# TensorE's memory product behind the large score run, DVE's low part of the feature map behind the last rows' maxima

**Trace summary.** How to read it: one execution, slowest core, us unless ns; L and a number is a source line. 1 busy time by engine, 2 the same in 40 slices (tenths; PEclk the granted TensorE clock), 3 DMA queues, 4 the chain that set the end, 5 groups by cost and what they waited for, 6 DMA issues and landing times.

```text
span 1057.4 us, 18762 instructions
## 1 busy us (share of the span) xinstructions
PE 1035.1 (98%) x6162; PEld 965.0 (91%) x6162; DVE 558.5 (53%) x1233; ACT 571.4 (54%) x1280; POOL 447.3 (42%) x434
## 2 busy tenths in 40 slices
PE   7999999998899999999999999999999999999998
PEld 5888888887899999999999999999999988888886
DVE  6888888888985444444553434346223342222221
ACT  5888888897655344443633334376555743223331
POOL 7777878897665043250623302073431840000000
PEclk9999999999999999999999999999999999999999
DMA  6322232220112312215153432134444454344442
GB/s 172 71 55 54 65 69 53 53 46 23 48 63 93 115 58 100 93 61 197 67 155 96 131 91 90 44 120 140 165 159 156 161 189 133 103 126 127 126 127 66
DMA packets 128051, 107.33 MB, mean 102 GB/s; under 512 B 66672, under 2 KB 121968, under 8 KB 127856
## 3 DMA queue, kind: packets, MB, share of 16 engines
q1 hardware_dynamic: 124336, 101.49, 31.6%
q10 hardware_dynamic: 3648, 4.98, 1.4%
HBM read 68.69 MB, written 37.75 MB: 101 GB/s over the span
## 4 chain that ended last, share of the span: by engine, by line
PE 87%; DVE 6%; issue 3%; POOL 1%; ACT 1%; DVEq 0%; DMA 0%; SPq 0%; POOLq 0%; ACTq 0%
PE psum L568 27%; PE psum L570 26%; PE psum L569 26%; PE psum L631 3%; PE psum L603 3%; DVE pT_l L939 2%; PE psum L544 2%; DVE xop L1029 1%; DVE prob L948 1%; POOL prob L1556 0%; DVE negmax L948 0%; DVE rowsum L959 0%; POOL phi_s L1524 0%; DMA beta_b<-in_beta_dram 0%; DVEq L945 0%
## 5 line engine op out<-in xcount | busy, mean ns | idle before, releaser
L568 PE MATMUL psum<-xop,wop 128*128 128x384 f32 x840 | 281.1, 335 | 4.7 <-ACT u L1350 2.9
L570 PE MATMUL psum<-xop,wop 128*128 128x384 f32 x840 | 280.6, 334 | 0.0
L569 PE MATMUL psum<-xop,wop 128*128 128x384 f32 x840 | 280.6, 334 | 0.0
L1035 DVE TENSOR_TENSOR hh<-hs,hh 128x384 fp32r<-128x384 f32 x168 | 111.6, 673 | 200.1 <-ACT hh L1344 199.8
L1344 ACT CAST hh<-hs 128x384 fp32r<-128x384 f32 x168 | 86.1, 513 | 211.8 <-PE psum L570 200.5
L568 PEld LDWEIGHTS psum<-xop,wop 128*128 128x128 f32 x840 | 157.7, 188 | 6.3 <-issue 6.3
L569 PEld LDWEIGHTS psum<-xop,wop 128*128 128x128 f32 x840 | 157.7, 188 | 0.0
L570 PEld LDWEIGHTS psum<-xop,wop 128*128 128x128 f32 x840 | 157.7, 188 | 0.0
L1580 POOL TENSOR_TENSOR wop<-wst,wop 128x512 fp32r<-128x512 f32 x60 | 80.5, 1362 | 89.4 <-ACT wop L1244 89.3
L568 PE MATMUL psum<-wo,hh 128*128 128x512 f32 x288 | 112.1, 389 | 0.0
L570 PE MATMUL psum<-wo,hh 128*128 128x512 f32 x288 | 112.1, 389 | 0.0
(11 more groups left out here) (156 smaller groups left out, 2052.0 us busy)
## 6 DMA issues: line engine op xcount, KB each, us to landing
hid<-v_ring SPq DMA_DIRECT2D x168, 192.0 KB, 1.9
hs<-hid SPq DMA_DIRECT2D x168, 192.0 KB, 2.4
wst<-in_moe_w_in_dram SPq DMA_DIRECT2D x10, 512.0 KB, 4.6
out_dram<-yo ACTq DMA_DIRECT2D x18, 256.0 KB, 3.1
q_in<-in_q_dram SPq DMA_DIRECT2D x32, 128.0 KB, 2.4
v_in<-in_v_dram SPq DMA_DIRECT2D x32, 128.0 KB, 2.2
wo_raw<-in_moe_w_out_dram SPq DMA_DIRECT2D x16, 256.0 KB, 3.4
k_in<-in_k_dram SPq DMA_DIRECT2D x30, 128.0 KB, 2.4
```

What stands on the lines that cost most here:

```text
L568: nc.tensor.matmul(dst, ah, bh, start=start, stop=False, skip_group_check=True)
L569: nc.tensor.matmul(dst, ah, bl, start=False, stop=False, skip_group_check=True)
L570: return nc.tensor.matmul(dst, al, bh, start=False, stop=stop, skip_group_check=True)
L1035: nc.vector.tensor_tensor(hh[:, slot, 1], hs[:, slot], hh[:, slot, 0], ALU.subtract).then_inc(hh_lo, 1)
```

**Starting point.**

| what | value |
|---|---|
| median of three runs | 1061.1 us |
| profiled execution, its own time | 1059.22 us |
| span of the profile | 1057.4 us |
| TensorE busy | 1035.1 us (98%) |
| weight loads busy | 965.0 us (91%) |
| DVE busy | 558.5 us (53%) |
| ACT busy | 571.4 us (54%) |
| POOL busy | 447.3 us (42%) |
| granted TensorE clock | 0.999 |

**Reference program.**

```python
scores = scale * np.matmul(q, k.transpose(0, 1, 3, 2))     # q: (4, 8, 576, 64)
a = softmax(np.where(causal, -1e9, scores))                # over the last axis
local = np.matmul(a, v)
q_p = np.where(q > 0, q, np.exp(q) - 1.0) + 1.0            # the feature map phi
mem_out = (q_p @ M_prev) / ((q_p * z_prev).sum(-1) + 1e-6)
x = g * mem_out + (1 - g) * local                          # g = sigmoid(beta)
x = silu(x @ w_gate) * (x @ w_val) @ w_out
h = x @ w_in
return h * sigmoid(1.702 * h) @ moe2_w_out
```

**Patch.** In each step of the pair loop, TensorE's memory product of the pair before is issued behind the 512-wide score run and behind the transposes of the next queries. On DVE the low part of the feature map is no longer the last operation of its pair; it is issued in the next step, behind the maximum of unit 0. For the last pair it stays where it was.

```diff
                 last_scores(m, par)
                 prob_transposes(n, old, 1)
                 prob_transposes(n, old, 2)
-                memory_part(n)
                 tile_scores(m, par, 3)
                 if not final:
                     tr_q(m + 1, old)
+                memory_part(n)
                 value_part(n, 0, 0)
...
                 max_unit(m, par, 0)
+                if not first:
+                    lo_phi(n)
                 lo(1)
                 lo(2)
                 make_norm(m, 0)
...
                 if not final:
                     make_phi(m + 1, 1 - par)
                 lo_p(m, 0)
-                lo_phi(m)
...
             pair(PAIRS - 1, 1, final=True)
+            lo_phi(PAIRS - 1)
```

**Forecast.** The prediction took TensorE and DVE taking turns over banks to bound the attention half, with DVE's later restart delaying TensorE's next scores. At 0.4 us, 15 pairs lose 6 us: 1061.1 + 6 = 1067 us, range 1063 to 1070 us.

**Effect.** The kernel now needs 0.51% more time.

The change makes the kernel slower: 1065.55 us (median of six runs, 1064.49 to 1066.89) against 1060.31 us before (median of six as well, 1059.22 to 1061.32), a ratio of 1.0051 with a 95% interval of 1.0038 to 1.0063. The instructions are the same in number, 18762; the span of the profiled execution went from 1057.4 to 1065.1 us.

A forecast was written before the change was run, and what follows sets the result against it.

The forecast's parts named there:

- DVE restarts later: Attention half: DVE must wait for the last rows' scores, restarting about 131.6 instead of 131.12, 0.48 us later.
- The loss per pair: Attention half: TensorE's next scores and everything behind them, DVE's later maxima included, move by 0.35 to 0.45 us per pair.
- slack put at 0.06 us: Between unit 2's maximum on DVE and TensorE's next scores: 0.25 us gap against 0.20 us release, about 0.06 us slack.
- The score run comes 0.9 us earlier, but DVE isn't waiting for it there.: TensorE's 512-wide scores come some 0.9 us earlier, but DVE is dense from 131.12 to 135.93, where unit 2's maximum ends.
- All pairs alike: Attention half: 15 pairs lose 0.4 us each, 6 us in all; nothing behind the half gives that back.
- The attention half, put at about 220 us: The span with 16 pairs, about 220 us, where TensorE and DVE take turns; one pair takes 15.22 us.
- The way to the other side: TensorE's small issue gaps close, DVE's late start is absorbed; 0.2 us gained per pair, near 1058 us; chance of faster 0.08.

**Why the prediction was right, and where its reasons were not.**

**The main cause.** The kernel lost 5.24 us because a pair of heads takes 15.46 instead of 15.22 us (2.9 us in all), and the last two pairs lose 1.05 and 1.35 us. Two waits grew out of the two moves, and each of them holds the longer period by itself. On TensorE the memory product had stood between the last rows' scores (unit 0) and the 512-wide scores; without it the scores come to their bank before DVE has taken the last rows' maximum out of it, and the weight loads wait 0.39 us for that maximum, which lengthens TensorE's chain by 0.23 us per pair. On DVE the low part of the feature map had filled the time until the last rows' scores were there; now DVE idles 0.48 us there, and the low part lies in a dense run of maxima behind it. With DVE's reduction shortened by 0.5 us the period stayed at 15.45 us; with 0.27 us taken off TensorE's product it stayed at 15.45 us; with both it fell to 15.19 us.

**DVE restarts later (predicted: 0.48 us, from 131.12 to about 131.6 on the clock of the trace before).** Right in kind and nearly in size. Counted from the end of the last rows' scores, DVE restarts 0.52 us later than before (0.17 us behind it instead of 0.35 us ahead), the maximum of unit 2, the second of the two 512-wide ones, ends 0.36 to 0.38 us later, and the run up to the maximum of unit 4 took 7.41 us (134.91 to 142.32) instead of 7.20 (131.47 to 138.67).

**The loss per pair (predicted: 0.35 to 0.45 us, taken as 0.4).** This term was too large: 0.22 us was measured. DVE's delay was carried over almost whole, less a slack put at 0.06 us (0.25 less 0.20) ahead of the 384-wide scores. That slack was larger: these scores began 0.25 us behind the end of unit 2's maximum before, 0.11 us after the change (139.73 to 139.84), and 0.05 us with TensorE's memory product shortened (137.95 to 138.00). And on DVE 0.19 us of the delay was swallowed where it used to wait for TensorE ahead of unit 3, the first 384-wide maximum, a wait that is gone after the change: 0.4 less 0.19 is close to 0.21, the difference of the two runs just given.

**"The score run comes 0.9 us earlier, but DVE isn't waiting for it there."** True of DVE, and the step that missed half of the cause. What the earlier scores themselves wait for was not asked. They start 1.09 us behind the end of the last rows' scores, not 0.93, since the maximum of unit 0 had to be done first. With the memory product moved alone, DVE's order as before, the period rose to 15.56 us and the kernel to 1064.8 us: that move costs by itself, and DVE had 0.52 us to spare meanwhile. With DVE's half added, unit 0's maximum no longer stands behind the low part; the wait falls from 0.49 to 0.39 us and the period to 15.46 us. That is all it gives, and the last two pairs take more than that back.

**All pairs alike (predicted: 15 pairs at 0.4 us, 6 us).** The total was near by luck: the sum of 6 us had the pairs at nearly twice their loss, and a second term came in that nobody had counted. In pairs 14 and 15 POOL also makes low parts of the first weights, in operations of 1.27 us. DVE's product on the norm, 128 by 10 from two tensors in SBUF, came some 0.4 us later against them and fell into the second operation: 1.05 us instead of 0.21, ending with it. With those operations moved behind the pairs the product took 0.16 us, pair 14 fell from 16.34 to 15.44 us, and pair 15's stretch by 0.88 of its 1.35 us. (The attention half, put at about 220 us, takes 16 times 15.22, or 244 us; the sum didn't use it.) The Trainium skill, page "SBUF — State Buffer", says in section "Who interferes with whom" that a DVE instruction with two SBUF inputs contends with a GpSimd (POOL) instruction that reads SBUF, and in section "SBUF: two separate sides" that whichever starts first has the shared pair of ports for the whole instruction. For this product the trace agrees: it ends at 232.75 us, the POOL operation at 232.72. It doesn't for every POOL operation: a DVE product of the row sums with both inputs in SBUF took 0.15 us at 142.24 us while POOL's clipping of the queries, SBUF to SBUF, ran from 141.18 to 142.99.

**The way to the other side (predicted: issue gaps close, 1058 us).** It didn't come: the gap of 0.17 us ahead of the 384-wide scores is there as before, now ended by DVE's maximum, and the gap ahead of the queries' transposes, 0.36 us, is now ended by the low part of the feature map.

What stays open: whether the earlier scores would pay with unit 0 in banks of its own, so that they need not wait for its maximum, and what the low part's move on DVE does by itself. Neither was tried.

**What to carry to other kernels.**

Work that stands between a producer and the next user of the same bank is cover: before it is moved away, look up which release the work behind it then meets, and when that release comes. Where two engines hand a bank back and forth, ask of each engine what it does in the time it can't use otherwise; an operation that fills such time can lengthen the chain anywhere else, as the low part of 0.75 us did here, by 0.36 us at the maximum of unit 2. And when a relief on one engine changes nothing, try it together with a relief on the other before the theory is dropped: here each alone gave nothing, and both gave 0.26 us per pair.

**What the runs showed of the hardware.**

A DVE instruction of 0.17 us took 1.05 us beside POOL. Both its inputs come out of SBUF, and a POOL operation on SBUF ran at that moment; the length went by when in the POOL operation it arrived: 0.21 us when it came 0.15 us before the end of one (226.48 against 226.63), 1.05 us when it came 0.25 us after the start of the next (231.70 against 231.45), both times ending within 0.1 us of the operation it met.

The same happens inside every pair, before and after the change, and so it isn't part of the loss: DVE's product of two row sums takes 0.60 us instead of 0.15 beside POOL's scaling of the scores. After the change it runs from 143.97 to 144.57 us, and the POOL operation that it meets from 143.87 to 144.56. But not every POOL operation does this: beside the clipping of the queries (141.18 to 142.99) the product of three row sums took 0.15 us at 142.24. No run here tells why.
